# Two of the first four w_out pieces on SyncE's queue, and three products of zeros for four

## The edit

The requests for pieces 0 and 2 go from ScalarE's queue to SyncE's, the first behind `w_col` and the second behind `w_row`. ScalarE's queue keeps the four w3 halves and pieces 1 and 3. The number of products of zeros is 3 and was 4.

```diff
-WARM = 4
+WARM = 3
...
         sp.dma_start(w_col[:, :, 0], w_dims).then_inc(s_w, 16)
+        sp.dma_start(staged(A_SLOTS, 0, wo_st[0]), wo_st[0]).then_inc(s_st[0], 16)
         sp.dma_start(w_row[:, :], w.rearrange("h d -> (h d)").unsqueeze(0)).then_inc(s_row, 16)
+        sp.dma_start(staged(A_SLOTS, 2, wo_st[2]), wo_st[2]).then_inc(s_st[2], 16)
         sp.wait_ge(s_st[1], 16)
         load_krT(0)
...
         start_w3_half(0, 0)
-        start_piece(0)
         start_w3_half(1, 0)
         start_piece(1)
         start_w3_half(0, 1)
         start_w3_half(1, 1)
-        start_piece(2)
         start_piece(3)
```

## The program it belongs to

```python
for t in range(S):
    cur = einsum('bhd,bhe->bhde', u[None] * kt, vt)
    y[:, :, t] = einsum('bhd,bhde->bhe', rt, state + cur)
    state = w[None, :, :, None] * state + einsum('bhd,bhe->bhde', kt, vt)
x = y.transpose(0, 2, 1, 3).reshape(3072, 384)
# first block: w1, w2 are 384x1024, w3 is 1024x1024, w_out is 1024x384
x = ((x @ w1) * (x @ w2) @ w3) @ w_out
# second block: w_in is 384x2048, w_out is 2048x384
h = x @ w_in
out = (h * cos(h)) @ w_out
```

## Baseline

| what | value |
|---|---|
| time, median of 3 runs | 788.01 us (787.43 to 788.25) |
| the profiled execution's own time | 788.06 us |
| its span in the trace | 786.6 us |
| TensorE (PE) busy | 781.4 us, 99% of the span |
| VectorE (DVE) busy | 428.1 us, 54% |
| ScalarE (ACT) busy | 376.6 us, 48% |
| GpSimd (POOL) busy | 349.8 us, 44% |
| chain of work that ended last | PE 99% |

### One profiled run, no edit

One profiled execution on the slowest core, in us unless ns is written; L12 is line 12 of the kernel. 1 busy time (PEld: TensorE's weight loads), 2 busy tenths in 40 slices (PEclk: granted clock), 3 DMA queues, 4 the chain that ended last, 5 costly groups with the idle time before them and its releaser, 6 DMA issues.

```text
span 786.6 us, 15802 instructions
## 1 busy us (share of the span) xinstructions
PE 781.4 (99%) x6500; PEld 673.1 (86%) x6500; DVE 428.1 (54%) x640; ACT 376.6 (48%) x648; POOL 349.8 (44%) x278
## 2 busy tenths in 40 slices
PE   9999999999999999999999999999999999999998
PEld 5999999888998889988888888888888888888886
DVE  7998655444545433123388555546554555554553
ACT  4634222222222213224467666656665665665664
POOL 2648666555656652221134444324333342433432
PEclk9999999999999999999999999999999999999999
DMA  8775354342434321202221010000001001001001
GB/s 337 268 245 174 91 152 147 97 138 78 140 105 145 90 87 33 71 20 61 62 80 41 1 41 0 1 30 12 1 1 40 1 1 40 1 1 40 1 1 40
DMA packets 47626, 57.32 MB, mean 73 GB/s; under 512 B 21825, under 2 KB 34242, under 8 KB 47554
## 3 DMA queue, kind: packets, MB, share of 16 engines
q1 hardware_dynamic: 34914, 45.83, 18.1%
q10 hardware_dynamic: 12640, 10.49, 4.2%
HBM read 46.86 MB, written 9.44 MB: 72 GB/s over the span
## 4 chain that ended last, share of the span: by engine, by line
PE 99%; ACT 0%; DVE 0%; issue 0%
PE p_h L1184 25%; PE p_acc L1184 13%; PE p_a L1184 13%; PE p_b L1184 13%; PE p_out L1429 8%; PE p_out L1426 8%; PE p_out L1425 8%; PE p_s L1208 2%; PE p_y L1224 2%; PE p_y L1220 1%; PE p_acc L1356 1%; PE p_acc L1348 1%; PE p_acc L1342 1%; PE p_acc L1345 1%; PE p_kv L1212 1%; PE p_b L1363 0%
## 5 line engine op out<-in xcount | busy, mean ns | idle before, releaser
L634 POOL TENSOR_TENSOR g_l<-g,g_h 128x512 fp32r<-128x512 f32 x96 | 150.4, 1566 | 241.1 <-ACT g_h L831 241.1
L498 POOL TENSOR_TENSOR g_l<-g,g_h 128x384 fp32r<-128x384 f32 (+1 forms) x56 | 70.8, 1265 | 132.2 <-ACT g_h L678 132.1
L1133 DVE TENSOR_TENSOR g<-angle,p_h 128x512 f32<-128x512 f32 x96 | 65.8, 686 | 108.8 <-ACT angle L840 108.8
L1426 PE MATMUL p_out<-g_h,wq_h 128*128 128x512 f32 x288 | 112.0, 389 | 0.0
L1184 PE MATMUL p_h<-y_h,wi_l 128*128 128x512 f32 x288 | 112.0, 389 | 0.0
L1184 PE MATMUL p_h<-y_l,wi_h 128*128 128x512 f32 x288 | 112.0, 389 | 0.0
L1184 PE MATMUL p_h<-y_h,wi_h 128*128 128x512 f32 x288 | 112.0, 389 | 0.0
L1425 PE MATMUL p_out<-g_h,wq_l 128*128 128x512 f32 x288 | 112.0, 389 | 0.0
L982 DVE TENSOR_TENSOR g<-g,p_b 128x384 f32<-128x384 f32 (+1 forms) x56 | 34.2, 610 | 113.9 <-PE p_b L1184 112.8
L831 ACT CAST g_h<-g 128x512 fp32r<-128x512 f32 x96 | 59.7, 622 | 66.9 <-PE p_out L1429 40.8
L673 ACT COPY g<-p_a 128x384 f32<-128x384 f32 (+1 forms) x56 | 29.4, 526 | 117.6 <-PE p_a L1184 114.8
(11 more groups left out here) (128 smaller groups left out, 1636.3 us busy)
## 6 DMA issues: line engine op xcount, KB each, us to landing
krT_raw<-in_kr_dims SPq DMA_DIRECT2D x24, 512.0 KB, 4.4
kr_raw<-in_kr_tokens SPq DMA_DIRECT2D x24, 384.0 KB, 4.9
v_raw<-in_v_tokens SPq DMA_DIRECT2D x24, 192.0 KB, 5.0
x_raw<-y_transposed SPq DMA_DIRECT2D x24, 192.0 KB, 2.5
out<-out_sb SPq DMA_DIRECT2D x17, 256.0 KB, 2.0
stage_b<-in_moe_w_in SPq DMA_DIRECT2D x8, 384.0 KB, 3.0
stage_b<-in_moe_w_out SPq DMA_DIRECT2D x8, 384.0 KB, 3.0
stage_a<-in_moe_w ACTq DMA_DIRECT2D x6, 384.0 KB, 5.4
```

The source lines that it names most:

```text
L498: nc.gpsimd.tensor_tensor(g1_l[:, n % 2, cols], g1[:, n % 2, cols], g1_h[:, n % 2, cols].bitcast(F32), ALU.subtract).then_inc(s_gl, 1)
L634: nc.gpsimd.tensor_tensor(g2_l[:, par, :], g2[:, par, :], g2_h[:, par, :].bitcast(F32), ALU.subtract).then_inc(s_g2l, 1)
L1133: nc.vector.tensor_tensor(g2[:, n % 2, :], angle[:, n % 2, :], p_h[n % 4][:, :], ALU.mult).then_inc(s_g2, 1)
L1426: mm(bank[t][:, :], wq_h[:, f, cols], g2_h[:, f % 2, :], start=False, stop=False)
```

## Measured

The edit hardly moved the run time (+0.22%).

The changed kernel takes 790.1 us (median of 9 runs, 789.34 to 791.38), the kernel before 788.25 us beside it (787.41 to 789.41). The ratio is 1.0022, 95% interval 1.0014 to 1.0031: slower by 1.85 us in the medians.

A forecast was written before the change was run, and what follows sets the result against it. The prediction took TensorE, busy 99% of the span, as the bound. An earlier w34 start, with half the difference in half-pace work gained, gave 788.0 - 0.5 = 787.5 us, range 786.6 to 788.7 us.

The forecast's parts named there:

- TensorE is the bound: Whole span: TensorE is busy 99% of it, and after the start it waits for no data.
- a shift of the w34 products reaches the end whole: From the w34 products to the end: only their earlier start or faster pace moves the end; expected gain 0.5 us.
- Two paces: Start of TensorE's work: 0.34 us per undisturbed instruction of 384 columns; one product of zeros less ends them 0.95 us earlier.
- when piece 0 lands: Ahead of the w34 products: piece 0, no longer behind a w3 half in its queue, lands at 4.5 to 5.4 us.
- the price of the gap: Between zeros and w34 products: if piece 0 comes no earlier, a small gap only cancels the gain.
- the gain is nil, with a small gap in its place: Start of the w34 products: the outcome if piece 0 comes no earlier than before, instead of a 0.5 us gain.
- a fixed moment: In the w34 products: pace still doubles at 6.9 us, so starting at 4.5 us does 2.4 us of half-pace work, not 1.4.
- The strongest way to a slower kernel: Before w34: gap restarts the doubling count at 5.4 us, 3.8 us more at half pace, 789.9 us; slower by over 0.2%: 0.06.

## Review

### Why the change made it slower, and where the prediction went wrong

**The main cause: TensorE stood idle for 1.56 us behind the zeros, and the pace of its matmuls doubled about 3.6 us later than before.** Three products of zeros end at 4.57 us. The first piece of w_out (piece 0) lands at 6.00 us, and the first products of w3 and w_out (w34) start at 6.13 us. They run at half pace (weight loads 0.64 us apart instead of 0.32) to about 10.6 us, where the kernel before doubled its pace at about 7 us. A start 0.62 us later and 1.46 us more for the first sixteen instructions make 2.08 us in the profiled runs; the medians are 1.85 us apart. With three products of zeros alone, requests untouched and a gap of 0.82 us, the sixteen took 7.78 us and the kernel 789.59 us beside 788.52 us. With the same three products begun 1 us later, so that no gap was left, the sixteen took 6.47 us and the kernel 788.87 us beside 788.37 us. With both requests moved and five products, so again no gap, the sixteen took 5.18 us and the kernel 787.97 us beside 788.52 us. These three, each with one profile and nine or ten timed runs, show that the cause is the gap, and not the count of zeros nor the new order of transfers.

**What was read rightly.** The prediction said that TensorE is the bound and that a shift of the w34 products reaches the end whole. The first product of the first block moved with it (51.9 against 49.7 us), and so did the end. Two paces were read slightly too slow, as a row of several instructions holds the tail of the last: the prediction took 0.34 us for an instruction of w34 and 0.95 us for a product of zeros. The sixteen undisturbed take 5.16 us in the chain, 0.32 us each, and one product less ended the zeros 0.85 us earlier. This did not decide the outcome.

**The step that failed first: when piece 0 lands.** The prediction let it come at 4.5 to 5.4 us, as it no longer stood behind a half of w3 in its queue. It came at 6.00 us, 4.49 us from the request instead of 3.9. With piece 0 alone moved it came at 5.65 and 6.0 us in two profiles, with both moved at 5.75 to 6.00 us in six, and with its request left on ScalarE's queue at 5.1 to 5.4 us in seven. The prediction counted what stood ahead of the piece in its queue, and not that the second half of w3 and piece 1 are now asked for 0.5 us earlier, at 1.5 and 1.99 us, on the other queue. Piece 2, at 2.35 us instead of 3.9 us, is not needed for the delay: moved alone, it left piece 0 at 5.3 us and delayed a half of w3 from 6.1 to 8.22 us, for which TensorE then waited 0.6 us. The Trainium skill, "DMA: Bandwidth & Descriptors", in the section "Queues, rings and completion order", says that a DMA engine goes round the queues that have work, packet by packet. These landings agree with it: the half of w3 that stood behind piece 0 in one queue is now asked for beside it on the other. No run isolates this mechanism.

**The step that failed next, and weighed more: the price of the gap.** With piece 0 no earlier, the prediction wrote "the gain is nil, with a small gap in its place". It took the doubling, which it put near 6.9 us, as a fixed moment. With three products of zeros and the requests of before, piece 0 came at 5.25 us, inside the predicted bounds, and the kernel still took 1.07 us more; with both requests moved and four products it took 0.06 us more. In the four profiles with gaps of 0.57 to 1.56 us ahead of the first w34 product the sixteen took 7.57 to 7.98 us (the one of 0.57 us is among the slowest three of its ten runs). In the twelve with a gap of 0.36 us or less, and no other wait between, they took 5.16 to 6.47 us.

**The right mechanism, at 6 chances in 100.** The strongest way to a slower kernel that the prediction named was this gap, with a loss of 1.9 us and 789.9 us, and it gave it 6 chances in 100. The mechanism is the one that was found. That the figures are so close to the 1.85 us and 790.1 us measured is in part chance: it took all 1.9 us from the pace, with piece 0 at 5.4 us, where the profile shows 0.62 us of later start and 1.46 us of pace. The rows of the kernel before should have made it likelier: piece 0 landed just when four products of zeros ended, so that one fewer left a gap of 0.9 us unless the piece came earlier, and the only ground for that was its place in the queue.

**Why some gaps did no harm.** With both moved and four products (gap 0.57 us) three of ten runs were above 790.3 us and the others at 789.26 us or below; with piece 0 alone moved (0.36 us) two of ten were near 790 us. Without a gap the moment also varied, with zeros from 1.64 us each time: near 5.0 us in one profile, about 7 us in another. The Trainium skill, "TensorE: Matmul & The Clock Gate", Part 1, says that the array falls to 1.2 GHz when idle and rises to 2.4 GHz under load, at a moment that varies from run to run because the gate does not start anew with the kernel. The pace in these rows, half and full, fits the two levels, and the scatter agrees; the clock column, at 1.00 throughout, does not show it. No run here shows a fall after the rise: with piece 2 alone moved TensorE idled 0.59 us after its pace had doubled, and went on at full pace. So it is a gap ahead of the first rise that raises the chance of a late one, from three runs in ten at 0.57 us to most at 0.82 us and above, as far as the times tell.

**What stays open.** In the profiled run of the changed kernel a further 0.8 us was lost in the first block. Of the nine other profiled runs with neither a late rise nor another wait among the first sixteen nor a late `w_col`, seven lost 0.8 to 1.8 us between the transpose that follows the first sixteen and the second block, and two 0.1 to 0.2 us (with five products of zeros and requests as before the transpose was 0.78 us early, and the second block 0.4 us late). Holding back SyncE's requests for one chunk so that pieces 6 to 9 came sooner did not remove it (788.65 us beside 788.54 us). It may be part of the spread, and of why a mended start gives little. In the changed kernel SyncE also asks for the attention's inputs 1.06 us later (8.08 against 7.02 us), as piece 1, for which it waits, lands later; whether this has a part is not shown. None of it is needed for the loss of the change: the transpose behind the first sixteen instructions starts 2.09 us later than before (13.71 against 11.62 us), more than the 1.85 us between the medians.

### What to carry to other kernels

Work that only keeps TensorE busy must reach to the landing of the first operand, with room to spare, because a gap can cost more than its length: with the requests of before, one product of zeros too many cost nothing that could be measured (ratio 1.0002, interval 0.9993 to 1.0012) and one too few cost 1.1 us; with both moved, one fewer raised the loss from 0.06 to 1.85 us. One too many is not shown to be free everywhere: with piece 0 alone moved the fifth product went with a time of 789.10 us beside 788.37 us (ratio 1.0008, interval 0.9998 to 1.0018). Read the landing time of that operand in the trace after any change of the order of requests, and don't credit a second queue with bandwidth: piece 2, asked for on it 2 us earlier, put a half of w3 back by 2.1 us. Keep small transfers ahead of large ones in a queue when a long chain hangs on them.

### What the runs showed of the hardware that had not been expected

- The 4 KB transfer of `w_col` landed 2.2 us after its request at the head of SyncE's queue and 4.2 us after it behind one piece of 384 KB, which cost the kernel 1.4 us of wait far from there.
- The pace of TensorE doubled although the clock column stood at 1.00 before and after: it must be read from the distance of the rows, 0.64 us against 0.32 us for 384 columns in float32.
- The same kernel, with both requests moved and four products of zeros, had seven runs from 787.90 to 789.26 us and three from 790.33 to 790.61 us; the profile of the slowest shows the late rise, at about 10.7 us, and the faster ones have no profile.
- An idle gap of 0.57 us or more ahead of the first doubling went with a late one in four of four profiles, while 0.59 us right behind the doubling left the full pace as it was.
